# Keys on values, scores on values and queries on the state as pairs of 64-column tiles in a gated linear attention kernel

**Profile.** How to read it: one execution, slowest core, us unless ns; L and a number is a source line. 1 busy time by engine, 2 the same in 40 slices (tenths; PEclk the granted TensorE clock), 3 DMA queues, 4 the chain that set the end, 5 groups by cost and what they waited for, 6 DMA issues and landing times.

```text
span 739.7 us, 11981 instructions
## 1 busy us (share of the span) xinstructions
PE 729.8 (99%) x4834; PEld 708.8 (96%) x4834; DVE 455.2 (62%) x869; ACT 198.7 (27%) x369; POOL 78.7 (11%) x125
## 2 busy tenths in 40 slices
PE   8999999999999999999999999999999999999998
PEld 7889999999999999999999999999999999999998
DVE  7997868797676966657788655473453725431222
ACT  1438111342113421124323422224212321212111
POOL 1022000030000300033110402001200010000000
PEclk9999999999999999999999999999999999999999
DMA  9757232231320322134316503002120110000000
GB/s 284 204 134 177 54 92 81 83 96 50 97 81 34 89 56 79 51 98 146 117 37 215 152 1 108 1 33 65 38 70 2 34 62 32 0 32 1 1 33 32
DMA packets 21432, 56.40 MB, mean 76 GB/s; under 512 B 2404, under 2 KB 14824, under 8 KB 21384
## 3 DMA queue, kind: packets, MB, share of 16 engines
q1 hardware_dynamic: 18104, 44.53, 19.8%
q0 software_dynamic: 3136, 11.07, 5.8%
q10 hardware_dynamic: 144, 0.13, 0.1%
HBM read 46.26 MB, written 9.46 MB: 75 GB/s over the span
## 4 chain that ended last, share of the span: by engine, by line
PE 94%; DVE 4%; issue 1%; DMA 1%; ACT 0%; SPq 0%; DVEq 0%
PE bank L1165 79%; PE bank L1223 5%; PE bank L1196 3%; PE bank L1219 2%; PE bank L1211 2%; PE bank L1186 1%; PE bank L1378 1%; PE bank L1254 1%; DVE u_kept L1125 1%; DMA decay_k_q<-in_akq 1%; DVE fwd_b L915 0%; DVE fwd L915 0%; DVE rev_b L903 0%; DVE w_in_lo L883 0%; DVE sm L933 0%
## 5 line engine op out<-in xcount | busy, mean ns | idle before, releaser
L1165 PE MATMUL bank<-ut_hi,w_c 128*128 128x384 f32 x576 | 162.8, 339 | 0.0
L1112 DVE SCALAR_TENSOR_TENSOR hidden_lo<-bank,hidden_hi 128x384 fp32r<-128x384 f32 x96 | 53.3, 555 | 124.6 <-ACT hidden_hi L837 123.3
L1165 PEld LDWEIGHTS bank<-ut_hi,w_c 128*128 128x128 f32 x576 | 105.4, 188 | 0.0
L837 ACT ACTIVATE hidden_hi<-bank 128x384 fp32r<-128x384 f32 x96 | 47.3, 492 | 194.2 <-PE bank L1165 193.4
L1165 PE MATMUL bank<-w_c_hi,hidden_hi 128*128 128x384 f32 x288 | 96.6, 336 | 0.5 <-DVE u_kept L1125 0.5
L1165 PE MATMUL bank<-w_c_hi,hidden_lo 128*128 128x384 f32 x288 | 96.3, 335 | 0.0
L1165 PE MATMUL bank<-ut_lo,w_c 128*128 128x384 f32 x288 | 96.3, 334 | 0.0
L1165 PE MATMUL bank<-w_c_lo,hidden_hi 128*128 128x384 f32 x288 | 96.2, 334 | 0.0
L1165 PE MATMUL bank<-w_sg_hi,vn_hi 128*128 128x384 f32 x192 | 66.4, 346 | 0.0
L1165 PE MATMUL bank<-w_sg_hi,vn_lo 128*128 128x384 f32 x192 | 64.2, 334 | 0.0
L1165 PE MATMUL bank<-w_sg_lo,vn_hi 128*128 128x384 f32 x192 | 64.2, 334 | 0.0
(11 more groups left out here) (193 smaller groups left out, 1440.7 us busy)
## 6 DMA issues: line engine op xcount, KB each, us to landing
decay_k_q<-in_akq SPq DMA_DIRECT2D x19, 673.8 KB, 5.1
x_scratch<-x_half SPq DMA_DIRECT2D x8, 579.0 KB
out_tiles<-u_kept SPq DMA_DIRECT2D x24, 192.0 KB, 2.0
values<-in_v SPq DMA_DIRECT2D x18, 192.0 KB, 5.0
x_quarters<-x_scratch SPq DMA_DIRECT2D x16, 168.9 KB
raw_first_a<-in_w_first SPq DMA_DIRECT2D x3, 768.0 KB, 9.6
raw_first_b<-in_w_first SPq DMA_DIRECT2D x3, 768.0 KB, 4.8
raw_weights_b<-in_w_second SPq DMA_DIRECT2D x3, 768.0 KB, 4.4
```

Of the source, the lines that this page charges most:

```text
L837: nc.scalar.activation(hid[0][:, i % 4, :], HB[i % 2][:, 0:HS], ACT.Relu).then_inc(hhi_done, 1)
L1112: nc.vector.scalar_tensor_tensor(out=hid[1][:, i % 4, :], in0=HB[i % 2][:, 0:HS], scalar=0.0, in1=f32(hid[0][:, i % 4, :]), op0=ALU.max, o ...
L1165: ins = nc.tensor.matmul(dst, a, c, start=start and n == 0, stop=stop and n == len(passes) - 1)
```

**Starting point.**

| | before |
|---|---|
| median time | 742.48 us |
| time of the profiled execution, its span | 741.56 us, 739.7 us |
| TensorE matmuls, weight loads, busy | 729.8 us (99%), 708.8 us (96%) |
| VectorE, ScalarE, GpSimd busy | 455.2, 198.7, 78.7 us |
| granted TensorE clock | 1.0 |
| matmul records | 4834 |
| chain that ended last: TensorE, VectorE | 94%, 4% |

**Computes.**

```python
for t in range(S):                       # attention: the part the change touches
    state = alpha[:, :, t, :, None] * state + np.einsum('bhd,bhe->bhde', k[:, :, t], v[:, :, t])
    y[:, :, t] = np.einsum('bhd,bhde->bhe', q[:, :, t], state)
...
h = gelu(x @ w_in); u, v = h[..., :512], h[..., 512:]           # first MLP
gated = u * (np.einsum('ts,bsd->btd', w_sg, layernorm(v) * g_ln) + b_sg[None, :, None])
x = x + gated @ w_out
...
u = x + np.real(np.fft.fft(np.fft.fft(x, axis=1), axis=2))      # second MLP
out = u + np.maximum(layernorm(u) @ w_ch1, 0.0) @ w_ch2
```

**Change tried.** Each of the three products of "out" writes to two halves of the partitions by separate matmuls. For keys on values, the pair of heads is taken apart: one matmul per head, with 48 loaded columns and 48 moving ones, to partitions 0 to 47 and 64 to 111, so that products between the two heads of a pair are not formed. For scores on values and queries on the state, the 128 queries (the loaded columns) are halved into 64 and 64, and each half meets the same moving operand as before. The semaphores of the results are raised once in each half, and all waits on them count double.

```diff
@@ -34,6 +34,7 @@
 G = H // 2
 PP = 2 * D
 HR = 64
+QUERIES = [slice(0, P // 2), slice(P // 2, P)]
 PR = HR + D
 NL = DM // 2 + 2
 L1 = DM // 2 + 1
...
@@ -935,7 +936,7 @@
                                                 ALU.mult).then_inc(sm_done, 1)
                 if step == "out" and c < NT - 1:
                     m = (NT - 1) * n + c
-                    dve.wait_ge(kv_done, m + 1)
+                    dve.wait_ge(kv_done, 2 * (m + 1))
                     kv = sc[0][0:PR, 0:G * PP].rearrange("p (g n) -> p g n", g=G)
                     if c == 0:
                         nc.vector.tensor_copy(st[:], kv).then_inc(st_done, 1)
...
@@ -1208,22 +1209,28 @@
                     pe.wait_ge(sm_done, 2 * i + 1)
                     if c < NT - 1:
                         for g in range(G):
-                            ins = nc.tensor.matmul(sc[0][0:PR, g * PP:(g + 1) * PP], kn[:, g, :],
-                                                   values[:, g * PP:(g + 1) * PP], start=True, stop=True)
-                        ins.then_inc(kv_done, 1)
+                            for j in range(2):
+                                at, cols = slice(j * HR, j * HR + D), slice((2 * g + j) * D, (2 * g + j + 1) * D)
+                                ins = nc.tensor.matmul(sc[0][at, cols], kn[:, g, at], values[:, cols], start=True,
+                                                       stop=True)
+                                if g == G - 1:
+                                    ins.then_inc(kv_done, 1)
                     pe.wait_ge(sm_done, 2 * i + 2)
                     if c >= 1:
                         pe.wait_ge(std_done, (NT - 1) * n + c)
                     for g in range(G):
                         if c >= 1:
-                            nc.tensor.matmul(ky[:, g * PP:(g + 1) * PP], qu[:, g, :], std[:, c % 2, g, :],
-                                             start=True, stop=False, skip_group_check=True)
+                            for q in QUERIES:
+                                nc.tensor.matmul(ky[q, g * PP:(g + 1) * PP], qu[:, g, q], std[:, c % 2, g, :],
+                                                 start=True, stop=False, skip_group_check=True)
                         for j in range(2):
                             h = 2 * g + j
-                            ins = nc.tensor.matmul(ky[:, h * D:(h + 1) * D], sm[:, g, j, :],
-                                                   values[:, h * D:(h + 1) * D], start=c == 0, stop=True,
-                                                   skip_group_check=True)
-                    ins.then_inc(y_done, 1)
+                            for q in QUERIES:
+                                ins = nc.tensor.matmul(ky[q, h * D:(h + 1) * D], sm[:, g, j, q],
+                                                       values[:, h * D:(h + 1) * D], start=c == 0, stop=True,
+                                                       skip_group_check=True)
+                                if h == H - 1:
+                                    ins.then_inc(y_done, 1)
 
             def wait_first_bank(step, i):
                 before = first_bank(step, i)[1]
```

More of the change, by code:

```diff
@@ L513, in load_chunk @@
                 if i >= NT + 2:
-                    sp.wait_ge(y_done, i - 1)
+                    sp.wait_ge(y_done, 2 * (i - 1))
                 sp.dma_start(val[:, c % 2, :], v_in[bass.ds(n * NT + c, 1)].rearrange(
@@ L695, in _ @@
             load_quarters(0)
-            pool.wait_ge(y_done, NT * B)
+            pool.wait_ge(y_done, 2 * NT * B)
             for x in range(2):
@@ L726, in split_hi @@
                 if n == 3:
-                    act.wait_ge(y_done, NT)
+                    act.wait_ge(y_done, 2 * NT)
                 nc.scalar.copy(pieces[n][0], stage_of(n)).then_inc(w_hi_done, 1)
@@ L741, in attend @@
                 if step == "out":
-                    act.wait_ge(y_done, i + 1)
+                    act.wait_ge(y_done, 2 * (i + 1))
                     nc.scalar.copy(yn[n % 2][:, c, :], ky[:, 0:DM]).then_inc(yn_done, 1)
@@ L917, in attend @@
                     dve.wait_ge(fwd_done, i + 1)
-                    need(dve, y_done, before)
+                    need(dve, y_done, 2 * before)
                     nc.vector.tensor_tensor(qu[:], keys_queries(raw)[:, 1], by_group(fwd)[:, :, 1:],
@@ L923, in attend @@
                     dve.wait_ge(std_zeroed, 1)
-                    need(dve, y_done, i - 1)
+                    need(dve, y_done, 2 * (i - 1))
                     for j in range(2):
```

**Forecast.** The prediction took TensorE, busy for 99%, to bound the span. It summed 35 us off the "out" products, less 4 for tiling changes and 4 lost to VectorE, to 27 us off: 715 us, range 701 to 736.

**After the run.** New time over old: 0.976, so faster.

| | before | after |
|---|---|---|
| median time | 741.87 us | 724.94 us (723.55 to 725.26, 4 runs) |
| ratio | | 0.976, 95% interval 0.974 to 0.978 |
| span of the profiled execution | 739.7 us | 723.5 us |
| TensorE matmul records | 4834 | 5538 |
| granted clock, mean over the span | 1.0 | 0.995 |

The 741.87 us are the median of four executions; the 742.48 above was that of the first three.

What follows compares the result with a forecast made beforehand.

Steps and rivals of the forecast that it cites:

- Loads set the pitch, and tiles of columns overlap like tiles of rows: TensorE's "out" step: pitch follows loaded columns, not moving ones; if column tiles overlap, a half load costs half of 58 ns.
- 59 us of the two queries' products become 32, 15 us of keys 7: "Out" over four batches: scores and queries fall from 59 to about 32 us, keys from 15 to about 7; 35 off.
- Changes of tiling cost 4 us: TensorE's "out" steps: changing tiling costs some 0.15 us over the pitch, about 4 us over 24 steps.
- 4 us lost to VectorE in the first 55 us: First 55 us, where VectorE is nearly full: a shorter TensorE step may wait for it; 4 us counted lost.
- Nothing lost behind 55 us: After the first 55 us: the forecast counted no loss to waits for VectorE there.
- The rival, 746 us: Column-tile loads do not overlap, or records cost a fixed 50 ns or more: about 746 us; chance of slower 0.08.

**Why the prediction was right in its direction and mechanism, and 10 us too hopeful.**

The kernel became 17 us faster because TensorE, which sets the time, loads the columns of two 64-column tiles at once: with the same tiles in an order that keeps neighbours in one tile the kernel took 748.9 us and not 724.9. In a later batch a chunk's "out" step, measured between the products around it, fell from 3.83 to 2.65 us. The forecast was 27 us (715 us, range 701 to 736); the measured time is 724.9 us.

- **Loads set the pitch, and tiles of columns overlap like tiles of rows.** Right, and shown by one run: with the same tiles but neighbours in the same tile, a record with 64 loaded and 48 moving columns took 53 ns and the kernel 748.9 us, more than the 741.9 of before. When the tiles alternate, scores on values come every 27 ns; 108 ns was the pitch with whole tiles.
- **59 us of the two queries' products become 32, 15 us of keys 7.** Too much by some 5 us of TensorE's own pace. Scores came as said (27 ns a record, 29 forecast), keys nearly (0.40 us a step, about 0.35 forecast). Queries on the state did not: 45 ns a record, because 96 columns move through a tile for each 64 loaded. With only 48 of the 96 moved, which leaves out the state's part for every second head, it was 30 ns, and a step 0.21 us shorter; 20 such steps are 4 us. The forecast took from whole tiles that only loaded columns count, which holds only as long as the load is the longer of the two: in one tile 64 loaded columns took 53 ns and 96 moving ones 95. But without this cost the time would have been much the same: the kernel with 48 moving columns took 724.7 us, no different from 724.9, and TensorE waited for VectorE in its later batches.
- **Changes of tiling cost 4 us.** About right. In a step the first tiled record starts 0.10 us later than a product would, and the last 8 scores with the way out take 0.10 us longer than 8 others: 0.2 us, about 5 us over 24 steps. Tiling the keys alone left the time where it was (741.7 us), tiling the queries' products alone gave 730.8 us; per step the two saved 0.10 and 0.77 us apart and 1.18 together, so for a short product tiled alone the way in and out eats the gain. Gain and cost together were forecast at 31 us over four batches; the later two batches gained 6.4 us each, which is 26 for four.
- **4 us lost to VectorE in the first 55 us.** The kind of loss was right, its size and its place were not, and of all terms this one missed most. Batches 0 and 1 gained 1.1 and 2.6 us in place of 6.4 each: 9.1 us lost. Batch 0 gains little, as VectorE is busy for 9.4 to 9.8 us of every 10 between 10 and 50 us; with whole tiles kept there the kernel took 726.8 us, so tiles in batch 0 are worth 1.9 us by the medians (1.3 by the traces) and not 6. That is 5.3 us lost where the forecast had 4.
- **Nothing lost behind 55 us.** The forecast did not see one place in batch 1 where the scores stand right behind an "out" and need VectorE's work on the queries. TensorE came there earlier, waited 2.3 us, and was then granted half the clock until 106 us; batch 1 lost 3.8 us in all, most of it there, and about 1.8 of it to the clock. With those scores put one product later on TensorE alone the changed kernel took 722.3 us, 2.6 less; the same move in the kernel before gave 0.9 us.
- **The rival, 746 us,** assumed that loads do not overlap or that a record costs 50 ns or more. It did not come; its time is near that of the kernel whose neighbours share a tile.

In sum: 25.8 us at the pace of the later batches, less 9.1 us lost in batches 0 and 1, less some 0.5 us after them, is the 16.2 us between the spans. Against the forecast 5 us are missing in the pace and 5 in the waits. The two are not independent: a faster pace would have gone into more waits, as the kernel with 48 moving columns shows.

**What to carry to other kernels.**

When weight loads set the pitch, splitting the output's partitions into two column tiles about halves the time of those products if neighbours alternate between the tiles, and saves nothing otherwise; put all small products of a stage in one tiling, since the short one tiled alone earned nothing here. Cost each product by the slower of its load and its moving side per tile (in one fp32 tile here 64 loaded columns took 53 ns a record, 96 moving ones 95), and each stage by the engine behind: a gain of TensorE is to be had only in stages where the next engine has room, and the places to look at are the small products that need what another engine makes from the step just shortened. After such a gain look at the order once more; one product moved was worth 2.6 us here, and finer tiles nothing.

**What the runs showed of the hardware that was not expected.**

- A record of a 32-column tile comes every 15 ns in a mix with 48 and 96 moving columns (24 records from 84.42 to 84.78 us), so in these steps neither the change's 27 ns a record nor twice its number of records met a lower bound of the engine.
- Whether the granted clock fell differed from one execution of the same kernel to the next. Of 17 timed executions of the kernel before, nine with a mean granted clock of 1.000 took 740.9 to 741.7 us, and six of 0.998 took 742.9 to 743.7. The four of the change had 0.995 to 0.998. With the fourth chunk's scores moved, four of five had 1.000, and the times lay within 0.5 us; with the same move in the kernel before, ten of twelve had 1.000. So the move seems to have bought steadiness too, by few executions. In two profiles, of the kernel with whole tiles in batch 0 and of that with filler there, the same two waits near 100 us (1.5 to 1.7 us and 0.7 us) left the clock at 1.00; in the changed kernel's profile it fell to 0.50, which cost about 1.8 us.
- Half the clock costs only what is late: filler that kept the clock up in batch 0 changed the end of its attention by 0.2 us.
- With 32-column tiles in all three products the steps were 0.28 us shorter, but the kernel took 729.2 us, with stops of up to 2.1 us that the profile puts down to no engine. With the fourth chunk's scores moved and filler in batch 0 besides, at as many instructions (16241 against 16205), these stops came to 0.7 us and the kernel took 724.2 us; the cause of the stops stays open.
